# Attention, MoE and soft-MoE in one kernel: a reordered opening, a dispatch three chunks earlier, output columns in three parts

### Which function is being tuned?

```python
# chunked local attention: 4 batches, 8 heads, 768 positions, head size 64
scores = (q_c @ k_full.T) / sqrt(D)       # 32 queries x (16 + 32 + 8 context + 8 memory keys)
a = softmax(scores);  out = a @ v_full
x = out as [3072, 512]
h = x @ w_in                              # 512 -> 2048
y = (h * sigmoid(h)) @ w_out              # 2048 -> 512, never formed by the kernel
logits = y @ phi                          # 32 slots; the kernel forms w2 = w_out @ phi
d = softmax(logits, over tokens);  slot_input = d.T @ y          # "dispatch"
slot_out[e] = relu(slot_input[e] @ w1[e]) @ w2[e]                # 8 experts, 4 slots each
c = softmax(logits, over slots);   result = c @ slot_out         # [3072, 512]
```

### What does the change do?

It does six things. (1) In the opening VectorE reads unit 0's scores by halves, its sums come before unit 1's scores, and half of unit 1's normalisation is VectorE's; in block 0 the scores go ahead of the values, the exponential one chunk earlier; GpSimd makes all low parts of w_in. (2) w_in is kept by pairs of chunks (high and low part of a pair side by side in 1 MB), so that a buffer is freed with every two chunks of the last block. (3) w2 is formed after chunk 9 of block 0, not 13, and the loads stand in another order. (4) The folds of blocks 0 to 5 are two fp32r products, of a high and a low part that VectorE makes. (5) The dispatch in the last block comes after chunk 4, not 7; the logits of its last chunk are added to the folded bank by a product with the spread w2_last. (6) The output columns go in three parts, 256, 128 and 128 wide, in seven rounds.

```diff
+COLS = [slice(0, 256), slice(256, 384), slice(384, 512)]
+ROUNDS = [(0, (1, 2)), (0, (3, 4)), (0, (5, 0)), (1, (1, 2, 3, 4)), (1, (5, 0)), (2, (1, 2, 3, 4)), (2, (5, 0))]
+DISPATCH_STEP = 4
-W_LOW_BEFORE = {2: (0,), 3: (2, 3), 4: (4, 5), 5: (6, 7)}
+W_LOW_BEFORE = {2: (0, 1), 3: (2, 3), 4: (4, 5), 5: (6, 7)}
...
         def raw_ps(b):
-            return pt_ps if b == LAST else lu_ps
+            return pt_ps if b >= LAST - 1 else lu_ps
...
         def pe_logits(pe, b, n):
-            pe.wait_ge(g_done, NCH * b + 4 * (n + 1))
-            for q in range(4):
+            chunks = 3 if b == LAST and n == NF - 1 else 4
+            pe.wait_ge(g_done, NCH * b + 4 * n + chunks)
+            for q in range(chunks):
...
         def pe_fold(pe, b):
+            if b == LAST:
+                pe.wait_ge(last_part, 1)
+                pe.wait_ge(raw_kept, 4 * LAST)
+                nc.tensor.matmul(raw_ps(b)[:, 0:TOKS[b]], fold[:], part[:, 0:TOKS[b]], start=True, stop=False)
+                pe.wait_ge(g_done, NCH * NB)
+                pe.wait_ge(w2_spread, 1)
+                nc.tensor.matmul(raw_ps(b)[:, 0:TOKS[b]], w2_last[:], gt_of(b, NCH - 1), start=False, stop=True)...
+                return
...
-            nc.tensor.matmul(raw_ps(b)[:, 0:TOKS[b]], fold[:], part[:, 0:TOKS[b]], start=True, stop=True).then_inc(fold_mm, 1)
+            nc.tensor.matmul(raw_ps(b)[:, 0:TOKS[b]], fold_r[:], part_hi[:, 0:TOKS[b]], start=True, stop=False)
+            nc.tensor.matmul(raw_ps(b)[:, 0:TOKS[b]], fold_r[:], part_lo[:, 0:TOKS[b]], start=False, stop=True).then_inc(fold_mm, 1)
...
-        def dispatch_step(b):
-            return 7 if b == LAST else 4
...
+                if b == 0 and at_pause:
+                    pe_scores(pe, scores_at(0, n))
                 if at_pause and values_at(b, n) is not None:
                     pe_values(pe, values_at(b, n))
-                if b == 0 and k == 13:
+                if b == 0 and k == 9:
                     pe_w2(pe)
...
-                if k % 4 == pause(b) + (b == 0) and scores_at(b, n) is not None:
+                if at_pause and scores_at(b, n) is not None:
                     act_exp(act, scores_at(b, n))
...
         def dve_part(dve, b):
-            nc.vector.tensor_copy(part[:, 0:TOKS[b]], lg_ps(b)[:, 0:TOKS[b]]).then_inc(part_done, 1)
+            nc.vector.tensor_copy(part_hi[:, 0:TOKS[b]], lg_ps(b)[:, 0:TOKS[b]]).then_inc(parthi_done, 1)
+            dve.wait_ge(parthi_done, b + 1)
+            nc.vector.tensor_tensor(part_lo[:, 0:TOKS[b]], lg_ps(b)[:, 0:TOKS[b]], part_hi[:, 0:TOKS[b]]..., ALU.subtract)...
...
-        for n in range(NF):
-            places += [(14 + n, h_mm, NCH * LAST + 4 * (n + 1)), (18 + n, h_mm, NCH * LAST + 4 * (n + 1))]
-            if n == 1:
+        for m in range(NCH // 2):
+            places.append((14 + m, h_mm, NCH * LAST + 2 * (m + 1)))
+            if m == 1:
                 places += [(i, u_mm, NB - 1) for i in (9, 10, 11)]
-        places += [(places[u][0], si_mm, 1) for u in range(NF)]
+        places += [(places[u][0], si_mm, u + 1) for u in range(NF)]
...
             load_v(0)
+            sp.wait_ge(qk_in[0], 16)
             load_w_in(0)
...
             load_w_in(2)
+            load_w_in(3)
             load_v(3)
-            load_w_in(3)
             load_qk(4)
-            load_v(4)
             sp.dma_start(phi_sb, phi).then_inc(phi_in, 16)
             load_wot(0)
             load_wot(1)
+            load_v(4)
             load_qk(5)
-            load_v(5)
             load_wot(2)
             load_wot(3)
+            load_v(5)
...
-            dve_scores(dve, 0)
-            dve_scores(dve, 1)
-            dve_sums(dve, 0)
-            dve_sums(dve, 1)
+            dve_first_scores(dve)
+            dve_sums(dve, 0)
+            dve_scores(dve, 1)
             pt_half(dve, nc.vector.tensor_copy, 0, 1)
+            dve_sums(dve, 1)
+            normalise(nc.vector, dve, 1, 4, 2 * PAIRS, p_half)
             dve_x(dve, 0)
             pt_half(dve, nc.vector.tensor_copy, 1, 1)
-            low_part(nc.vector, dve, 1, wl_first)
+            dve_scores(dve, 2)
             dve_x(dve, 1)
-            dve_scores(dve, 2)
...
-            for e in range(E):
-                ffn2(pe, 1, e)
-                if e == 0:
-                    slot_outputs(pe, 0)
-                if e % 2 and e // 2 < ROUNDS:
-                    outputs(pe, 0, e // 2)
+            for part in (1, 2):
+                for e in range(E):
+                    ffn2(pe, part, e)
+                    if e == 0:
+                        slot_outputs(pe, part - 1)
+                    if e % 2 and part == 1 and e < 6:
+                        outputs(pe, e // 2)
+                    if part == 2 and e in (1, 3):
+                        outputs(pe, 3 + e // 2)
```

More of the change, by code:

```diff
@@ L1 @@
+import itertools
 from contextlib import ExitStack
@@ L62, in pause, with width, words, by_token @@
     return 2 if b == 0 else 1
-def by_token(rounds):
+def width(r):
+    return COLS[ROUNDS[r][0]].stop - COLS[ROUNDS[r][0]].start
+def words(r):
+    return 4 * len(ROUNDS[r][1]) * width(r)
+def by_token(stored):
     import numpy as np
-    y = np.empty((NT * QT // 128, 128, DM), rounds.dtype)
+    y = np.empty((NT * QT // 128, 128, DM), stored.dtype)
     tiles = y.reshape(NT, QT, DM)
[L70 to L76, removed]
-            else:
-                tiles[0:4, :, cols] = got[1][:, 0:64]
-                tiles[NT - 4:NT, :, cols] = got[1][:, 64:128]
+    for r, (part, groups) in enumerate(ROUNDS):
+        sixth, at = STORED[r]
+        cols = COLS[part]
+        got = stored[sixth][:, at:at + words(r)].reshape(128, len(groups), 4, width(r)).transpose(1, 2, 0, 3)
+        for rows, G in zip(got, groups):
+            if G:
+                y[4 * G - 2:4 * G + 2, :, cols] = rows
+            else:
+                tiles[0:4, :, cols] = rows[:, 0:64]
+                tiles[NT - 4:NT, :, cols] = rows[:, 64:128]
     return y.reshape(NT * QT, DM)
@@ L111, in moe_program @@
         eB = at("eB", 4096, [128, TMAX])
+        part_hi = at("part_hi", 3584, [128, TMAX], fp32r)
+        part_lo = at("part_lo", 4096, [128, TMAX], fp32r)
         stats = at("stats", 4608, [128, 8])
@@ L252, in pe_scores @@
                 pe.wait_ge(acc_done, 4 * dispatched - 1)
[L253 to L260, removed]
+            for ps in (range(0, 2), range(2, 4)) if u == 0 else (range(PAIRS),):
+                if ps[0]:
+                    last.then_inc(s_first, 1)
+                for t, c, p, h2 in itertools.product(range(2), range(2), ps, range(2)):
+                    a, r = place_of(p, h2)
+                    at = (2 * t + c) * WIN
+                    last = nc.tensor.matmul(s_of(u)[32 * r:32 * r + 32, a, at:at + WIN], q_of(u, t, c, p, h2),
+                                            k_of(u, t, c, p, h2), start=True, stop=True)
             last.then_inc(s_mm, 1)
@@ L264, in pe_probs_T @@
             pe.wait_ge(p_done, u + 1)
+            if u == 1:
+                pe.wait_ge(p_half, 1)
             if u:
@@ L290, in pe_mlp @@
                 pe.wait_ge(x_done, FIRST[b + 1])
[L291 to L294, removed]
+            if b == 0 and q % 2 == 0:
+                pe.wait_ge(wl_done, 2 * n + q // 2 + 1)
             if c >= 2:
@@ L298, in pe_mlp @@
             for kc in range(KC):
-                for w, lo in ((wh, 0), (wl, 0), (wh, 1)):
-                    last = nc.tensor.matmul(h_ps[k % 2][:, 0:TOKS[b]], w[:, n, kc, q * 128:(q + 1) * 128],
-                                            x[:, lo, kc, 0:TOKS[b]], start=(kc == 0 and w is wh and lo == 0),
+                for w, lo in ((0, 0), (1, 0), (0, 1)):
+                    last = nc.tensor.matmul(h_ps[k % 2][:, 0:TOKS[b]], w_pair[:, k // 2, w, kc, k % 2 * 128:k % 2 * 128 + 128],
+                                            x[:, lo, kc, 0:TOKS[b]], start=(kc == 0 and w == 0 and lo == 0),
                                             stop=(kc == KC - 1 and lo == 1))
@@ L366, in pe_block @@
                     pe_fold(pe, b - 1)
-                if b and k == dispatch_step(b):
+                if b and k == DISPATCH_STEP:
                     pe_dispatch(pe, b - 1, NUN if b == LAST else scores_at(b, 0) + 1)
+                if b == 0 and at_pause:
+                    pe_scores(pe, scores_at(0, n))
                 if at_pause and values_at(b, n) is not None:
@@ L374, in pe_block @@
                     pe_logits(pe, b, n - 1)
-                if b == 0 and k == 13:
+                if b == 0 and k == 9:
                     pe_w2(pe)
-                if at_pause and scores_at(b, n) is not None:
-                    pe_scores(pe, scores_at(b, n), b if k > dispatch_step(b) else 0)
-                if b == 0 and k == 14:
+                if b and at_pause and scores_at(b, n) is not None:
+                    pe_scores(pe, scores_at(b, n), b if k > DISPATCH_STEP else 0)
+                if b == 0 and k == 10:
                     pe_w2_T(pe)
```

(152 more changed lines are left out.)

67 lines of the change are left out of this document (37 added, 30 removed).

### Where does the old version spend its time?

How to read it: one execution, slowest core, us unless ns; L and a number is a source line. 1 busy time by engine, 2 the same in 40 slices (tenths; PEclk the granted TensorE clock), 3 DMA queues, 4 the chain that set the end, 5 groups by cost and what they waited for, 6 DMA issues and landing times.

```text
span 471.7 us, 12280 instructions
## 1 busy us (share of the span) xinstructions
PE 451.2 (96%) x5460; PEld 332.6 (71%) x5460; DVE 274.4 (58%) x532; ACT 138.7 (29%) x255; POOL 45.3 (10%) x43
## 2 busy tenths in 40 slices
PE   5899999999999999999999999999999999999982
PEld 5799667777876787767777777787677778643551
DVE  5657457765586566766665675568544566551233
ACT  2655233232331322323332323323222121210022
POOL 2476000000000000000000000000000000010000
PEclk9999999999999999999999999999999999999998
DMA  8979222321142153303331231130150479999997
GB/s 330 405 295 375 90 95 96 103 92 50 60 191 55 49 190 101 102 1 102 103 96 51 57 101 60 47 131 1 27 243 0 179 263 406 376 401 423 421 423 323
DMA packets 14308, 81.59 MB, mean 173 GB/s; under 512 B 1584, under 2 KB 1712, under 8 KB 7856
## 3 DMA queue, kind: packets, MB, share of 16 engines
q1 hardware_dynamic: 14256, 80.81, 45.4%
HBM read 74.51 MB, written 6.29 MB: 171 GB/s over the span
## 4 chain that ended last, share of the span: by engine, by line
PE 85%; DMA 6%; DVE 4%; ACT 1%; POOL 1%; issue 1%; DVEq 0%; POOLq 0%
PE h_ps L300 55%; PE o_ps L282 6%; DMA unit<-w 5%; PE lpu_ps L316 5%; PE lpu_ps L336 4%; PE sx_ps L259 3%; PE pt_ps L268 2%; PE sx_ps L336 2%; PE h_ps L964 1%; PE sx_ps L901 1%; POOL sc L776 1%; PE lpu_ps L324 1%; PE h_ps L901 1%; DMA qk_sb<-qk 1%; PE o_ps L944 1%
## 5 line engine op out<-in xcount | busy, mean ns | idle before, releaser
L300 PE MATMUL h_ps<-x_odd,wh 128*128 128x512 f32 x384 | 126.8, 400 | 0.0
L505 DVE SCALAR_TENSOR_TENSOR gT<-gT,h_ps 128x512 f32<-128x512 f32 (+1 forms) x108 | 66.4, 615 | 95.5 <-ACT gT L404 95.0
L404 ACT ACTIVATE gT<-h_ps 128x512 f32<-128x512 f32 (+1 forms) x108 | 58.6, 543 | 185.5 <-PE h_ps L300 184.5
L300 PEld LDWEIGHTS h_ps<-x_odd,wh 128*128 128x128 f32 x384 | 72.1, 188 | 21.4 <-issue 5.1
L300 PE MATMUL h_ps<-x_even,wh 128*128 128x512 f32 x256 | 85.0, 400 | 0.0
L300 PE MATMUL h_ps<-x_odd,wl 128*128 128x512 f32 x192 | 74.9, 390 | 0.0
L515 DVE STREAM_TRANSPOSE gB<-gT 128x512 f32<-128x512 f32 x80 | 56.7, 708 | 2.1 <-issue 0.3
L300 PEld LDWEIGHTS h_ps<-x_even,wh 128*128 128x128 f32 x256 | 48.0, 188 | 12.6 <-issue 2.2
L776 POOL TENSOR_TENSOR sc<-sc,row_stats 128x512 f32<-128x512 f32 x23 | 24.0, 1045 | 280.2 <-DVE row_stats L489 280.2
L300 PE MATMUL h_ps<-x_short,wh 128*128 128x256 f32 x256 | 50.6, 290 | 0.3 <-DVE x_short L494 0.3
L300 PE MATMUL h_ps<-x_even,wl 128*128 128x512 f32 x128 | 49.9, 390 | 0.0
(11 more groups left out here) (185 smaller groups left out, 495.4 us busy)
## 6 DMA issues: line engine op xcount, KB each, us to landing
unit<-w SPq DMA_DIRECT2D x31, 1024.0 KB, 9.3
qk_sb<-qk SPq DMA_DIRECT2D x24, 640.0 KB, 5.5
v_sb<-v SPq DMA_DIRECT2D x24, 512.0 KB, 3.6
out<-unit SPq DMA_DIRECT2D x6, 1024.0 KB, 7.4
w_stage<-w_in SPq DMA_DIRECT2D x4, 1024.0 KB, 8.0
wot<-w_outT SPq DMA_DIRECT2D x4, 1024.0 KB, 8.8
unit<-w_out SPq DMA_DIRECT2D x4, 1024.0 KB, 5.4
unit_acc<-w SPq DMA_DIRECT2D x1, 1024.0 KB, 10.2
```

Of the source, the lines that this page charges most:

```text
L300: last = nc.tensor.matmul(h_ps[k % 2][:, 0:TOKS[b]], w[:, n, kc, q * 128:(q + 1) * 128], x[:, lo, kc, 0:TOKS[b]], start=(kc == 0 and w is ...
L404: nc.scalar.activation(gt_of(b, k), h_ps[k % 2][:, 0:TOKS[b]], ACT.Tanh, scale=0.5).then_inc(tanh_done, 1)
L505: nc.vector.scalar_tensor_tensor(out=gt_of(b, k), in0=gt_of(b, k), scalar=1.0, in1=h_ps[k % 2][:, 0:TOKS[b]], op0=ALU.add, op1=ALU.mult).t ...
```

### How long did it take before?

| what | value |
|---|---|
| median of 3 runs | 473.82 us |
| the profiled execution | 473.49 us, span 471.7 us |
| busy shares | PE 96%, PEld 71%, DVE 58%, ACT 29%, POOL 10% |
| chain that ended last | PE 85%, DMA 6%, DVE 4% |
| DMA, first four slices of 11.8 us | 330, 405, 295, 375 GB/s |
| DMA, last eight slices | 263, 406, 376, 401, 423, 421, 423, 323 GB/s |
| logits on w2c (L316), idle before | 0.7 us, for DVE w2c L568 |
| low part of w_in (L499), 128x1024 | GpSimd 2.37 us, VectorE 1.23 us |
| loads of w_outT (1 MB each) | issued from 28.0 to 36.2 us, 8.8 us to landing (median) |
| w2 formed (L346) | 50.7 to 54.3 us |

### Faster or slower?

New time over old: 0.9933, so faster.

The changed kernel takes 470.6 us (median of 4 runs, 470.35 to 471.48), the kernel before 473.7 us beside it: a ratio of 0.9933, 95% interval 0.9919 to 0.9946. It is faster by 3.1 us. The forecast was 7.1 us, and 470.6 lies above its range. The profiled execution took 471.48 us, the slowest of the four, with a span of 469.5 us.

A forecast was written before the change was run, and what follows sets the result against it. TensorE was taken to bound the kernel until about 430 us, with the DMA queue full from about 390 us. Terms 1.4 + 2.6 + 0.7 + 1.9 - 1.5 + 1.2 + 0.8 = 7.1 us take 473.8 to 466.7 us, range 464.3 to 469.8.

The forecast's parts named there:

- w2 after chunk 9: Block 0: forming w2 near 37 us must wait for all of w_outT, landing at 38 to 39 us; costs about 1.5 us.
- The third part of the columns: End of the kernel: bytes are unchanged, so a third part gains no more than the 0.8 us of unused DMA share.
- The opening: Start of the kernel: unit 0's sums go before unit 1's maximum and subtraction, and a 1.3 us GpSimd wait; gains 1.4 us.
- Four waits for the probabilities: Block 0: four transposes' waits for GpSimd should vanish because scores and exponentials come earlier; gains 2.6 us.
- the wait for w2c: TensorE's wait for w2c was to go; gains 0.7 us.
- The folds: Blocks 0 to 4: two fp32r products, about 0.48 us, replace a float32 fold of 0.86 us; gains 1.9 us.
- The last block: From 375 to 390 us: finer buffer release and early dispatch regain about 1.2 us of DMA idle time.
- The strongest way to slower: Block 0: last w_outT loads land near 45 us, TensorE stands 8 us at chunk 9, time 474.8 us; slower 0.02.

### Why was the prediction too high by 4 us?

The change makes the kernel faster by 3.1 us (470.6 against 473.7), where 7.1 us were forecast. The main cause of the gain is shorter work and shorter waits on TensorE ahead of the weight loads: a cheaper fold in six blocks, no waits for the probabilities in block 0, and a shorter last block. The main cause of the shortfall is that two parts of the change, the early w2 and the third part of the output columns, give more than half of it back. With w2 formed late again and the output columns in two parts, the kernel takes 465.9 us, 8.1 us less than the kernel before beside it. Left out of the forecast's sum, these two terms leave 7.8 us. That the two numbers are so close is partly luck: the opening was forecast 0.9 us too high, and the end of the last block gave 1.3 us that the forecast did not have.

- *w2 after chunk 9 was to cost 1.5 us, because the last w_outT load would land at 38 to 39 us: this step failed.* The load landed at 43.0 us and w2 held TensorE for 7.6 us instead of 3.6, so it cost 4.0 us there. With w2 alone moved back to chunk 13 the kernel took 467.8 us, 2.8 us less. The estimate divided bytes by the rate of the queue, which tells when the bulk has passed. TensorE waits for the last share of a transfer: with the loads behind it held back, the DMA share fell to 0.42 at 39 us, and the transfer landed at 42.8 us all the same. The Trainium skill (DMA: Bandwidth & Descriptors, the section on why a DMA increments its semaphore by 16 and not by 1) says that a DMA runs on up to 16 engines that finish independently, and the semaphore counts them; the falling share ahead of the landing agrees. Secondly, starting on the loads that were there did not help: the other 26 of w2's 32 instructions took 3.62 us, all 32 took 3.64 before, because the eight that read the last load run one after another, about 0.43 us apart, and all eight were still to come.
- *The third part of the columns was to gain up to 0.8 us, since the bytes are unchanged and the DMA queue sets the end: this step failed with its sign.* With two parts instead the kernel took 468.7 us, 1.9 us less, and 465.9 instead of 467.8 us with w2 late. The bytes are unchanged, but what fills the queue is not. The forecast read a piece of 24.93 us on the chain before as waiting for weights. It was the time from a load's issue to its landing, and TensorE had stood still for 1.7 us of it, so there was little room for more work on TensorE. Three parts put one more fold and two rounds of outputs ahead of the last part, and products of 128 columns are too short to cover the copies of a round: between the first and the last output fold lie 18.0 us, 11.2 with two parts, and 5.2 us of VectorE's copies stand on the chain there, none with two parts. The last second-layer weights had landed at 452.4 us, but the last fold comes at 460.1 us. The stores issued so far are through before the next are ready, the queue runs dry (23 GB/s from 462 to 464 us), and the last store is issued only at 464.6 us. In the tail the kernel had moved from the DMA's bound to TensorE's and VectorE's, and the forecast went on reckoning with the first.
- *The opening was to gain 1.4 us: this step failed too; the start of block 0 moved from 19.01 to 18.53 us, 0.5 us.* Unit 0's probabilities were transposed 0.9 us earlier (10.72 against 11.60 us). Unit 1's were not (14.25 against 14.22 us): VectorE now sums unit 0 ahead of its work on unit 1, and TensorE waited 0.84 us for unit 1's probabilities and then 0.27 us for the qk load of unit 2, which landed at 15.13 us. What was won is a wait of 0.8 us for VectorE's copy of unit 1's transposed probabilities, which is gone. Counting the pieces removed, without asking what would end next, was the fault.
- *Four waits for the probabilities, 2.6 us, and the wait for w2c, 0.7 us, were to go: they went.* With w2 late the first fold comes at 69.31 us instead of 73.47, 4.2 us for opening and block 0 together, against the 4.7 us that the forecast's terms ahead of this fold make (1.4, 2.6 and 0.7).
- *The folds were to bring 1.9 us: right for the five folds that the forecast counted.* (Its terms, four times 0.4 and once 0.2 us, make 1.8.) It left out the fold of the sixth block, which changes too. A float32 fold of 512 columns holds TensorE for 0.86 us on the chain; the two fp32r products start 0.23 us apart. From the first to the sixth fold the kernel takes 300.74 instead of 302.68 us. With float32 folds put back it took 472.2 us, 1.6 us more. The Trainium skill (FP8 and Floating Point Precision, TensorE Precision Notes) counts 4 passes for true FP32; 0.86 us against 0.23 us for one fp32r product of the same size is a ratio of 3.7, which agrees.
- *The last block was to regain 1.2 us of DMA idle time: right in kind and about in size.* From 370 to 400 us it idles 3.4 instead of 5.0 us. What that was worth in time no run isolates: with the dispatch alone put back to chunk 7 the DMA idles 8.6 us and the kernel takes 473.0 us, but in the new order of loads that is worse than the kernel before. On top came a term that the forecast put at nothing: from the last chunk to the last dispatch TensorE takes 4.0 instead of 5.3 us. There the logits of the last chunk are now added behind the fold, and nine of eighteen filler products (keep_busy) are gone, which the list of the change does not name; no run tells the two apart.
- *The strongest way to slower, a landing near 45 us and 8 us of waiting:* the landing came within 2 us of it (43.0), but the cost was half as large, since TensorE reached w2 at 39 us, not 37. The 474.8 us given for it do not follow from the forecast's terms: 8 in place of 1.5 us makes 473.2 us.

Open: a gap of 1.4 us on TensorE at 457.23 us, before the last second-layer products, that the profile calls "issue", with no event that ends it. The DMA's records show a fetch of 16 KB of instructions that starts at 456.2 us and takes 1.0 us, and TensorE goes on 2.5 us after its start. The same gap, at the same instruction and 2.4 to 2.5 us long from such a fetch to its end, stands in the other three profiles with three parts in which TensorE does not wait for the last weights (1.7 us with w2 late, with float32 folds, and with the later loads held back). With two parts there is neither a gap nor a fetch at this place. That the fetch causes the gap is likely, not shown. It matters for the third part of the columns: in the profiled executions three parts end 1.1 us later than two (spans 469.5 and 468.4 us), and 0.6 us later with w2 late (465.4 and 464.8), less than the gap. So it stays open whether the third part would cost anything without it. Open too is why the last share of the w_outT load lags.

### What carries over to other kernels?

When work is moved ahead of its data, ask when the last share of the last load lands, with a margin beyond bytes over bandwidth (here it was 4 us), and read the cost from the distance to the next instruction, not from the listed waits. "The DMA queue sets the end" holds only as long as something is queued: before splitting the last stage finer, add up the serial chain of products, folds and copies it makes and see whether the queue outlasts it. A long DMA piece on the chain is the time from issue to landing, not the time that the engine stood still; the list of waits has that. A release that stands early in a load queue's order holds back all behind it, so order and timing of releases are one decision.

### What did the runs show of the hardware?

- A 1 MB transfer landed more than 3 us after the DMA's mean share had fallen to 0.42, with nothing behind it in the queue (0.30, 0.10 in the next stretches; landing at 42.8 us).
- 26 of the 32 instructions that form w2 (32 columns of weights each) took 3.62 us, the same as all 32 (3.64 us) when their data are there. They start in sets of up to four within 0.03 us of one another, 0.42 to 0.46 us from set to set, so the eight that read the last load set the time.
- 32 products of the second layer with 256 columns took 1.93 us in one list entry, with 128 columns 1.08 us.
- In four profiles TensorE stood 1.4 to 1.7 us at the same instruction, and went on 2.4 to 2.5 us after the start of a 16 KB instruction fetch; the DMA share in the stretches of 2 us around it was 0.96 or more. That the fetch holds it is likely, not shown.
